# Attention and an MLP on one core: a staging buffer, a head's copy, a load and weight sums in other places

### Which function is being tuned?

```python
def reference(q, k, v, w_in, w_out):         # q, k, v: 4 batches, 8 heads, 576 x 64
    q_rot, k_rot = rotate(q), rotate(k)      # rotary embedding: x * cos + swapped halves * sin
    scores = matmul(q_rot, k_rot.T) / 8
    attn = exp(scores - scores.max(-1))
    attn = attn / (attn.sum(-1) + 1e-9)
    x = (attn @ v) as [2304 tokens, 512]
    h = x @ w_in                             # 512 x 2048
    g = h * tanh(log1p(exp(min(h, 20))))     # h itself in place of the log above 20
    return g @ w_out                         # 2048 x 512
```

### What does the change do?

- The copy of h of chunk 1 (h_second) gets memory of its own, inside what wout_hi's last tiles take later. weights_high of the last twins waits for g_mul 2 for that. ScalarE's copy no longer waits for x_scaled.
- load_r(1), the reciprocals for block 1, is issued right after load_x(1), once x of block 0 is scaled; x_high_part(1) comes before the exponential of chunk 2 in ScalarE's order.
- ScalarE, after its step 0, copies the second head of pair 1 into qk_b, with a semaphore of its own (second_moved); SyncE leaves that DMA out.
- load_v(1, 14) is issued before the reciprocals and weights of step 14.
- The sums of twins 0 to 3 are spread over GpSimd's steps 5 to 12; twin 4's stay in step 14, where 12 parts ran before.

```diff
--- before.py
+++ after.py
@@ -82,8 +82,9 @@
 TWINS = FT // 2
 SEVEN = 6
 HALF_T, HALF_M = TB // 2, DM // 2
-SUMS_IN_STEP = {10: ((0, 0), (0, 1)), 11: ((0, 2), (0, 3)), 12: ((1, 0), (1, 1)), 13: ((1, 2), (1, 3)),
-                14: tuple((twin, part) for twin in (2, 3, 4) for part in range(4))}
+SUMS_IN_STEP = {step: tuple((twin, part) for part in parts) for step, twin, parts in (
+    (5, 0, (0, 1)), (6, 0, (2, 3)), (7, 1, (0, 1)), (8, 1, (2, 3)), (9, 2, (0, 1)), (10, 2, (2, 3)), (11, 3, (0, 1)),
+    (12, 3, (2, 3)), (14, 4, (0, 1, 2, 3)))}
 
 
 
@@ -211,6 +212,7 @@
         first_moved = [sem(f"first_moved_{e}") for e in range(2)]
         rope_done = [sem(f"rope_done_{e}") for e in range(2)]
         qk_moved = [sem(f"qk_moved_{e}") for e in range(2)]
+        second_moved = sem("second_moved")
 
         s_done = [sem(f"s_done_{e}") for e in range(3)]
         max_done = [sem(f"max_done_{e}") for e in range(3)]
@@ -299,8 +301,7 @@
         xb_l = both("xb_l", [P, KC, TB], F32R)
         y_sb = both("y_sb", [P, 2, DM])
 
-        h_second = y_sb.rearrange("p t d -> p (t d)")
-        x_rec = h_second.rearrange("p (c t) -> p c t", c=KC)
+        x_rec = y_sb.rearrange("p t d -> p (t d)").rearrange("p (c t) -> p c t", c=KC)
 
 
         one = ExitStack()
@@ -333,6 +334,9 @@
         def sb2(name, shape, dt=F32):
             return top.enter_context(nc.sbuf_tensor(name, shape, dt))
 
+        with ExitStack() as early_h:
+            early_h.enter_context(nc.sbuf_tensor("below_h_second", [P, FT - 2, DM], F32))
+            h_second = early_h.enter_context(nc.sbuf_tensor("h_second", [P, CHUNKS * TB], F32))[:]
         wout_hi = sb2("wout_hi", [P, FT, DM], F32R)
         t_hi = sb2("t_hi", [P, SEVEN, 3, HALF_M], F32R)
         m_sb = sb2("m_sb", [P, 2, CHUNKS * TB])
@@ -422,6 +426,8 @@
                 sp.dma_start(v_st[:, e, :, :], head).then_inc(v_loaded[e], 16)
 
             def move_qk(e, p, m):
+                if (e, p) == (1, 1):
+                    return
                 sp.wait_ge(rope_done[e], p)
                 sp.dma_start(qk_b[D:P, e, m, :], qk_a[0:D, e, m, :]).then_inc(qk_moved[e], 16)
                 sp.dma_start(qk_b[0:D, e, m, 0:SIDE], qk_a[D:P, e, m, 0:SIDE]).then_inc(qk_moved[e], 16)
@@ -487,7 +493,7 @@
 
             def load_r(b):
                 if b == 1:
-                    sp.wait_ge(g_mul, 2)
+                    sp.wait_ge(x_scaled, KC)
                 elif b > 1:
                     for t in range(2):
                         sp.wait_ge(y_stored[t], 16 * (b - 1))
@@ -524,19 +530,21 @@
                 sp.wait_ge(rope_done[e], PAIRS - 1)
                 sp.wait_ge(x_stored[e], 32 * PB)
             load_x(0)
+            load_v(1, 14)
             sp.wait_ge(r_stored, R_PARTS)
             load_r(0)
-            second_half(14, 0)
+            load_w(14, 0)
+            store_x(1, 13)
             step(15, 1)
             store_x(0, 15)
             load_x(1)
+            load_r(1)
             store_x(1, 15)
             for e in range(2):
                 store_r(1, e)
             for e in range(2):
                 sp.wait_ge(x_stored[e], 32 * PAIRS)
             sp.wait_ge(r_stored, 2 * R_PARTS)
-            load_r(1)
             for b in range(2, NB):
                 load_x(b)
                 store_y(b - 2)
@@ -711,8 +719,10 @@
                 buf = score_buf(word, m, p)
                 if e == 2:
                     wait_score_banks(word, n)
-                    if due(p):
-                        pe.wait_ge(qk_moved[1], 32 * p)
+                    if p == 1:
+                        pe.wait_ge(second_moved, 2)
+                    elif due(p):
+                        pe.wait_ge(qk_moved[1], 32 * (p - 1))
                     else:
                         pe.wait_ge(first_moved[1], 3)
                         pe.wait_ge(first_rotated[1][1], 1)
@@ -938,6 +948,13 @@
                 nc.scalar.activation(qk_b[D:P, e, 0, SIDE:S], qk_a[0:D, e, 0, SIDE:S],
                                      ACT.Copy).then_inc(first_moved[e], 1)
 
+            def move_second_pair():
+
+                act.wait_ge(rope_done[1], 1)
+                nc.scalar.activation(qk_b[D:P, 1, 1, :], qk_a[0:D, 1, 1, :], ACT.Copy).then_inc(second_moved, 1)
+                nc.scalar.activation(qk_b[0:D, 1, 1, 0:SIDE], qk_a[D:P, 1, 1, 0:SIDE],
+                                     ACT.Copy).then_inc(second_moved, 1)
+
             def exps(word, p, m):
                 t, e = tile_of(word)
                 if e == 2:
@@ -993,6 +1010,7 @@
                     act.wait_ge(p_sums, 4 * twin + 4)
                 else:
                     act.wait_ge(w_out_loaded, 16 * FT)
+                    act.wait_ge(g_mul, 2)
                 nc.scalar.activation(wout_hi[:, f].rearrange("p f d -> p (f d)"),
                                      wout_raw[:, f].rearrange("p f d -> p (f d)"), ACT.Copy).then_inc(w_hi, 1)
                 if twin < SEVEN:
@@ -1027,6 +1045,8 @@
             move_second(1)
             for n in range(PAIRS + 1):
                 step(n, n % 2)
+                if n == 0:
+                    move_second_pair()
 
             def exp_of(b, c):
 
@@ -1052,7 +1072,6 @@
                                      ACT.Copy).then_inc(h_copied, 1)
 
             def copy_second_h():
-                act.wait_ge(x_scaled, KC)
                 act.wait_ge(cap_done, 2)
                 nc.scalar.activation(h_second, hidden_banks(1), ACT.Copy).then_inc(h_copied, 1)
 
@@ -1077,8 +1096,8 @@
             copy_second_h()
             tanh_log(0, 1)
             weights_high(5)
+            x_high_part(1)
             tanh_softplus(0, 2)
-            x_high_part(1)
             tanh_softplus(0, 3)
             weights_high(6)
             weights_high(7)
```

### What does the profiler show before the change?

The page is one execution under the profiler, slowest core; times in us unless marked ns, Lnnn a source line. Parts: engine busy times, 40 slices in busy tenths (PEclk is TensorE's granted clock), DMA queues, the critical chain, the costliest instruction groups (busy, mean ns, idle before and its releaser), DMA issues.

```text
span 616.4 us, 15078 instructions
## 1 busy us (share of the span) xinstructions
PE 605.3 (98%) x5850; PEld 521.3 (85%) x5850; DVE 490.4 (80%) x930; ACT 400.8 (65%) x630; POOL 241.5 (39%) x242
## 2 busy tenths in 40 slices
PE   8899999999999999899999999999999999999997
PEld 5566666666666679899999999999999999999997
DVE  6687887887887869989968869688689688696876
ACT  5688787887887879773746564655647465646542
POOL 3777797868989983310401202103004012021000
PEclk9899999999999999999999999999999999999999
DMA  5677776777766630112102102101121021020000
GB/s 196 187 226 216 216 220 202 202 231 217 234 201 189 181 109 3 34 35 69 36 1 70 35 0 68 34 34 34 34 68 33 1 68 34 0 68 0 35 0 34
DMA packets 45120, 59.40 MB, mean 96 GB/s; under 512 B 5008, under 2 KB 32784, under 8 KB 45072
## 3 DMA queue, kind: packets, MB, share of 16 engines
q1 hardware_dynamic: 45072, 58.76, 32.3%
HBM read 42.60 MB, written 9.51 MB: 85 GB/s over the span
## 4 chain that ended last, share of the span: by engine, by line
PE 68%; POOL 16%; issue 5%; DMA 4%; DVE 3%; SPq 2%; ACT 1%; POOLq 0%; ACTq 0%; DVEq 0%
PE ps_h L858 10%; PE ps_y L872 10%; PE ps_h L859 9%; PE ps_h L860 9%; PE ps_y L871 9%; PE ps_y L873 9%; PE ps_s L778 5%; PE ps_s L706 4%; POOL start_t L581 4%; POOL raw_b L581 3%; POOL qk_a L589 3%; PE ps_t L746 2%; POOL win_lo L605 2%; DMA win_raw<-w_in 1%; POOL x_raw L632 1%
## 5 line engine op out<-in xcount | busy, mean ns | idle before, releaser
L858 PE MATMUL ps_h<-xb_h,win_hi 128*128 128x256 f32 x576 | 160.6, 279 | 1.5 <-POOL xb_l L645 1.5
L859 PE MATMUL ps_h<-xb_l,win_hi 128*128 128x256 f32 x576 | 160.0, 278 | 0.0
L860 PE MATMUL ps_h<-xb_h,win_lo 128*128 128x256 f32 x576 | 159.9, 278 | 0.0
L1140 DVE TENSOR_SCALAR_CACHE_REDUCE minus_s<-ps_s 128x576 f32<-128x576 f32 x144 | 106.0, 754 | 29.7 <-PE ps_s L706 27.3
L632 POOL TENSOR_TENSOR x_raw<-x_raw,y_sb 128x256 f32<-128x256 f32 x36 | 32.8, 940 | 234.9 <-DMA y_sb<-r_early 142.2
L1035 ACT ACTIVATE m_sb<-m_sb 128x1024 f32<-128x1024 f32 x36 | 38.1, 1059 | 124.7 <-DVE m_sb L1228 123.8
L858 PEld LDWEIGHTS ps_h<-xb_h,win_hi 128*128 128x128 f32 x576 | 108.3, 188 | 3.1 <-issue 1.4
L859 PEld LDWEIGHTS ps_h<-xb_l,win_hi 128*128 128x128 f32 x576 | 108.1, 188 | 0.4
L860 PEld LDWEIGHTS ps_h<-xb_h,win_lo 128*128 128x128 f32 x576 | 108.1, 188 | 0.0
L706 PE MATMUL ps_s<-qk_b,qk_a 64*128 64x288 f32 (+1 forms) x320 | 95.4, 430 | 3.3 <-DMA qk_b<-qk_a 2.9
L957 ACT ACTIVATE prob<-minus_s,neg_max 128x576 f32<-128x576 f32 x128 | 97.7, 767 | 0.2 <-DVE minus_s L1140 0.2
(11 more groups left out here) (94 smaller groups left out, 1318.0 us busy)
## 6 DMA issues: line engine op xcount, KB each, us to landing
raw_b<-qk_in SPq DMA_DIRECT2D x15, 576.0 KB, 5.2
start_t<-qk_in SPq DMA_DIRECT2D x14, 576.0 KB, 5.3
v_st<-v_in SPq DMA_DIRECT2D x32, 160.0 KB, 4.2
x_transposed<-xt SPq DMA_DIRECT2D x64, 72.0 KB, 4.0
x_raw<-x_transposed SPq DMA_DIRECT2D x9, 512.0 KB, 3.8
y_out<-y_sb SPq DMA_DIRECT2D x18, 256.0 KB, 2.1
qk_b<-qk_a SPq DMA_DIRECT2D x30, 144.0 KB, 2.5
win_raw<-w_in SPq DMA_DIRECT2D x16, 256.0 KB, 5.0
```

Source lines behind the costliest of these rows:

```text
L858: nc.tensor.matmul(o, wh, xb_h[:, k, :], start=(k == 0), stop=False)
L859: nc.tensor.matmul(o, wh, xb_l[:, k, :], start=False, stop=False)
L860: mm = nc.tensor.matmul(o, wl, xb_h[:, k, :], start=False, stop=(k == KC - 1))
L1140: nc.vector.tensor_scalar(minus_s[:, ring(word)], ps_s[:, score_buf(word, m, p), :, 0:SIDE], -1.0, None, ALU.mult, ALU.min, accum_out=neg_ ...
```

### How fast was the old version?

| what | value |
|---|---|
| time, median of 3 | 615.88 us (615.81 to 617.59) |
| profiled execution, its own time | 618.47 us |
| its span | 616.4 us |
| TensorE busy | 605.3 us, 98% |
| VectorE busy | 490.4 us, 80% |
| ScalarE busy | 400.8 us, 65% |
| GpSimd busy | 241.5 us, 39% |
| granted clock, mean | 0.997 |
| attention ends, first hidden product starts | 226.3 us |
| scores of the tails (ST) of step 3 start | 51.57 us |
| qk_b<-qk_a, issue to landing, median | 2.5 us |

### What happened to the run time?

The kernel needs nearly the same time, 0.45% less.

Beside the kernel before in the same session, the changed kernel takes 0.9955 of its time (95% interval 0.9938 to 0.9973): 614.68 us median of 22 runs against 616.50 of 22. On the forecast's base of 615.88 us that ratio is 2.8 us less (1.7 to 3.8). The forecast was 3.7 us less. The medians lie only 1.8 us apart, the means (614.30 and 617.14) 2.8: five of the 22 runs of the kernel before took 619.4 us or more.

What follows compares the result with a forecast made beforehand. TensorE, busy 98% of the span, was taken as the bound, so only shortening its stops counts. Start 2.5 + end of the attention 1.0 + block 0 0.2 = 3.7 us: 615.88 to 612.2 us, in 8 of 10 cases 609.8 to 614.6.

Steps and rivals of the forecast that it cites:

- The start: Tail scores of the second pair: the 1.9 us stop and the low clock's 1.65 us go, up to 3.5; 2.5 us counted.
- half clock: At the start, behind the 1.9 us stop: clock 0.50 of full speed for 3.3 us, costing 1.65 us.
- the 1.0 us held back: Pair 3's move lands near 49.1, its scores would want it at 48.1; so 2.5 of up to 3.5 us counted.
- The end of the attention: V comes sooner, freeing 1.2 us; GpSimd's shorter step 14 gives nothing; about 1.0 us stays.
- Block 0: Waits for gl (0.6) and xb_l (1.5): the second goes, 1.9 us of new waiting for gl comes; net gain 0.2.
- The sums: Moving 20 sums a few GpSimd steps earlier costs nothing, as GpSimd has 2 to 3 us idle per step.
- The other side: Start's stop and low clock only move to pair 3 (gain 0), contention eats 3 us in block 0: 617.8 us; slower 0.05.

### Why was the prediction right, and where its terms were not?

The change made the kernel 0.45% faster, 2.8 us (1.7 to 3.8); 3.7 was forecast. The main cause is that ScalarE moves the second head of the second pair, which takes TensorE's stop of 1.4 to 1.9 us before the scores of that pair's tail away: with this move alone the kernel took 614.87 us against 616.31 (0.998, 0.9959 to 1.0), and among runs of like granted clock 1.6 to 1.8 us less. V's load sooner seems to add a little (alone 0.9983, 0.9963 to 1.0004; 0.4 to 0.6 us at like clock); x sooner adds nothing that the totals show. With the change less its part on x the ratio was 0.9959, with all of it 0.9955 and 0.9949.

The clock has no part in the gain that shows. It was below 0.999 in 39 of 70 runs of the kernel before and in 16 of 30 of the changed one, and the medians fell from 615.49 to 612.66 us among the runs above that and from 617.62 to 615.07 among those below.

**The start: 2.5 us were forecast.** The forecast took a stop of 1.9 us and a half clock behind it of 1.65 us, and held 1.0 back for a later stop. Right in kind for the stop: with the move it is gone in every trace. The half clock's price was right too: with products of zeros in the stop the clock stayed 1.00, and 1.66 us of the delay that they caused was made up for. The five traces with the DMA move and nothing in the stop reach step 4's product with V at 62.89 to 65.32 us (mean 63.96), the eight with ScalarE's move at 61.21 to 63.80 (mean 61.87): 2.1 us. That the size was near is luck, two errors against each other. The half clock was counted whole, but it is there in two of those five traces only, with stops of 1.87 and 1.79 us before it, and not with 1.35, 1.48 and 1.51, and the three without it had one in block 0. And the 1.0 us held back, because GpSimd's rotation of later pairs would not start sooner, wasn't due: the feared stop in the fourth step came in no trace; one in eight has a stop of 1.86 us one step earlier. In the changed kernel's first trace the move for that step was issued by 45.69 us in place of 46.99. The third pair's rotation began at 21.1 to 22.6 us in the eight traces and at 21.9 to 22.9 in the six with the DMA move, 0.6 us sooner in the mean; why isn't shown, since the load that it waits for is issued ahead of the move in both.

**The end of the attention: 1.0 us was forecast.** It is 0.4. The wait of 1.2 us for V in the profile before was the longest of its kind: from the product before it to the first hidden product it took 17.10 us there, but 15.80 to 16.25 in the five others with V's load in the old place (mean of the six 16.22). With V sooner it is 15.80 or 15.81 each time. Of the two gains this is the one that was mis-sized more, in proportion: one trace's row was taken for the kernel's.

**Block 0: a gain of 0.2 us was forecast.** The mechanism was right. x came sooner, the four waits for its low part (1.5 us) went, and the low part moved beside VectorE's sums of chunk 1, which took 0.85 in place of 0.42 us; TensorE's wait for gl (the low part of that chunk's values for the output projection, which VectorE makes from those sums) rose from 0.6 to 2.6 us, where the forecast had 0.6 + 1.9. By making GpSimd wait until that chunk is split, the wait for gl fell to 0.9 us and the whole to 611.06 us, beside 612.99 for the changed kernel and 616.06 for the one before. What the forecast had not counted is the half clock from 253.4 to 256.7 us behind the long wait, 1.65 us. On the other side it had left out that the short waits cost more than the profile lists for them. In the timeline of the kernel before, at the four waits for xb_l:

```profile
260.14 0.28 PE L873 MATMUL ps_y<-t_hi,gl 128*128 128x256 f32 x1
261.20 0.36 PE L858 MATMUL ps_h<-xb_h,win_hi 128*128 128x256 f32 x1 [0.78 <-POOL xb_l L645]
...
261.98 0.39 PE L858 MATMUL ps_h<-xb_h,win_hi 128*128 128x256 f32 x1 [0.19 <-POOL xb_l L645]
...
262.86 0.39 PE L858 MATMUL ps_h<-xb_h,win_hi 128*128 128x256 f32 x1 [0.25 <-POOL xb_l L645]
...
263.73 0.39 PE L858 MATMUL ps_h<-xb_h,win_hi 128*128 128x256 f32 x1 [0.25 <-POOL xb_l L645]
...
264.20 0.28 PE L858 MATMUL ps_h<-xb_h,win_hi 128*128 128x256 f32 x1
```

The last of these rows starts 4.06 us after the first. It is the thirteenth product after it, and the products of this stretch follow each other every 0.12 us, so 1.5 us would do: 2.5 us are lost, where the four waits are listed with 1.5. As a whole block 0 without a half clock took 63.6 to 63.7 us with about 2 us of waits and 60.6 with 0.5. The balance of x's part is near zero: 0.999 of the time (0.9965 to 1.0015) with it alone.

The Trainium skill, SBUF — State Buffer, section "SBUF: two separate sides", says that VectorE and GpSimd share one pair of ports, held as a lock for a whole instruction by whichever starts first: a GpSimd operation, or one of VectorE in its two-port mode, or with two SBUF inputs, the last only against a GpSimd operation that reads SBUF. The traces agree that such operations delay each other: the sums of two SBUF inputs go from 0.42 to 0.85 us, GpSimd's four from 2.83 to 3.83. They agree less on a lock for the whole instruction: one after the other the eight would take 4.5 us (1.7 and 2.83), and beside each other they took 4.1, from 247.36 to 251.46 us (GpSimd's times in the profile are rough).

**The sums: nothing was forecast, nothing came.** (The forecast speaks of 20 sums; 16 change their step.) With the sums spread alone the kernel took 0.9997 of the time (0.9978 to 1.0016). GpSimd's spare time in step 14 became a wait of 6.03 us for w_in's load.

**The other side.** The strongest way to a slower kernel, 617.8 us, wanted the gain of the start to be nil and 3 us lost in block 0. Neither happened as a whole, though parts of both were seen: a stop of 1.86 us in step 2 in one trace, and 2.0 us more wait for gl in all.

What stays open: the time with the move alone fell by 1.2 us (0 to 2.5), while the traces have 2.1 for the start. Against the three traces with the stop and no half clock behind it (mean 63.06) the eight are 1.2 us sooner, as the times have it; the rest of the 2.1 is the half clock of the other two. Five traces without one there (the kernel before once more, the three kernels with the move, V or x alone, and the one with products of zeros) had one in block 0, while the two with one in the start had none in block 0. But the change without its part on x had a half clock in neither place, so what decides whether one comes isn't shown.

### What carries over to other kernels?

A row of one trace is one draw: a wait on a DMA and the low clock behind it should be looked up in a second trace of the same kernel before either is counted in a sum. Work of GpSimd on SBUF that is brought forward should be placed where VectorE's chain isn't waited for; here one semaphore wait on it was worth 1.9 us by the medians of one session (611.06 and 612.99), beside about 3 for the whole change, and no timed run with it had a lower clock. When a chain on one engine is the bound, moving a piece of work behind one result puts it ahead of the next, so look at who waits for that one.

### What did the runs show of the hardware?

- A stop of 1.79 or 1.87 us was followed by 3.3 us of clock at 0.50 (1.2 GHz of 2.4), and stops of 1.35, 1.48 and 1.51 in the same place were not. A stop of 1.86 us in step 2 of another trace was not either. In the second trace of the kernel before, five stops between 250 and 260 us, together 2.2 us (0.38, 1.12, 0.19, 0.26, 0.26), were; in its first trace five such stops, together 2.1 us (0.63, 0.78, 0.19, 0.25, 0.25), were not. So the length of a stop alone doesn't tell.
- The same kernel's span was 616.4 and 613.5 us in two traces. Of 70 timed runs of it 39 had a granted clock under 0.999, with a median 2.1 us above the others.
- The landing of a small DMA move differs between executions: the stop for the same one was 1.35 to 1.87 us.
- TensorE loses more by four short waits than their sum in the profile: 2.5 us against 1.5 listed.
- VectorE's sums of two SBUF inputs (128x256, f32) took 0.42 us alone and 0.85 beside GpSimd's tensor_tensor of SBUF tiles, whose four took 2.83 us alone and 3.83 beside them.
